# First MoE: transposes of h placed inside the second half's product and inside the down product

### Which function is being tuned?

```python
# N, D, E, F = 3072, 512, 8, 1024
logits = x @ w_gate + modality_bias[modality_id]
e_idx = np.argmax(logits, axis=1)
for e in range(E):
    mask = e_idx == e
    if not mask.any():
        continue
    h = np.maximum(x[mask] @ w1[e], 0.0)
    out[mask] = gate_w[mask, None] * (h @ w2[e])
```

### What does the change do?

The second half of the up product is cut in two. TensorE's order for a tile becomes: 12 matmuls of the first half, 6 of the second, transposes of the first half of h, transposes of the previous y, the other 6 matmuls of the second half, transposes of the next x, 6 down matmuls, transposes of the second half of h, 18 down matmuls with the gate logits where they were. ScalarE's order becomes: relu of the first half, copy of the first transposed half, relu of the second half, copy of the next x, copy of the second transposed half. VectorE's and GpSimd's code is the same as before.

```diff
-            def up_product(t, e):
-
-                pe.wait_ge(x_lo, t + 1)
-                for half in range(2):
-                    cols = slice(half * F // 2, (half + 1) * F // 2)
-                    for c in range(DC):
-                        if half == 0:
-
-                            pe.wait_ge(w1_lo[0], e * WP + c + 1 + WP)
-                        hp = h_ps[half][:]
-                        pe.matmul(hp, xh[:, c, 0:P], w1h[:, c, cols], start=(c == 0), stop=False)
-                        pe.matmul(hp, xh[:, c, 0:P], w1l[:, c, cols], start=False, stop=False)
-                        mm = pe.matmul(hp, xl[:, c, 0:P], w1h[:, c, cols], start=False, stop=(c == DC - 1))
-                    mm.then_inc(h_ready, 1)
+            def up_product(t, e, half, chunks):
+
+                if half == 0:
+                    pe.wait_ge(x_lo, t + 1)
+                cols = slice(half * F // 2, (half + 1) * F // 2)
+                hp = h_ps[half][:]
+                for c in chunks:
+                    if half == 0:
+                        pe.wait_ge(w1_lo[0], e * WP + c + 1 + WP)
+                    pe.matmul(hp, xh[:, c, 0:P], w1h[:, c, cols], start=(c == 0), stop=False)
+                    pe.matmul(hp, xh[:, c, 0:P], w1l[:, c, cols], start=False, stop=False)
+                    mm = pe.matmul(hp, xl[:, c, 0:P], w1h[:, c, cols], start=False, stop=(c == DC - 1))
+                    if c == DC - 1:
+                        mm.then_inc(h_ready, 1)
...
-            def down_product(t, e):
-                for f in range(FC):
+            def down_product(t, e, chunks):
+                for f in chunks:
...
-                    up_product(t, e)
+                    up_product(t, e, 0, range(0, DC))
+                    up_product(t, e, 1, range(0, DC // 2))
                     transpose_h(t, 0)
-
                     pe.wait_ge(y_copied, t + 1)
                     transpose_rows(yt_ps, y_rows, yp_ready)
+                    up_product(t, e, 1, range(DC // 2, DC))
                     pe.wait_ge(gathered, t * 16 + 32)
                     transpose_rows(x_ps, x_rows, xp_ready)
+                    down_product(t, e, range(0, FC // 4))
                     transpose_h(t, 1)
-                    down_product(t, e)
+                    down_product(t, e, range(FC // 4, FC))
...
                     act.activation(h_rows[:, half * F // 2:(half + 1) * F // 2], h_ps[half][:], ACT.Relu
                                    ).then_inc(h_kept, 1)
-                for half in range(2):
+                    if half == 1:
+                        high_x1(t + 1)
                     act.wait_ge(ht_ready, t * 2 + half + 1)
                     act.copy(hh[:, half * FC // 2:(half + 1) * FC // 2, 0:P],
                              ht_ps[half][:].rearrange("p (f n) -> p f n", n=P)).then_inc(h_hi, 1)
-                    if half == 0:
-                        high_x1(t + 1)
```

### What did one profiled run look like?

The page is one execution under the profiler, slowest core; times in us unless marked ns, Lnnn a source line. Parts: engine busy times, 40 slices in busy tenths (PEclk is TensorE's granted clock), DMA queues, the critical chain, the costliest instruction groups (busy, mean ns, idle before and its releaser), DMA issues.

```text
span 1096.9 us, 21645 instructions
## 1 busy us (share of the span) xinstructions
PE 986.5 (90%) x6814; PEld 849.6 (77%) x6815; DVE 473.6 (43%) x1503; ACT 443.1 (40%) x993; POOL 499.9 (46%) x462
## 2 busy tenths in 40 slices
PE   5999999999489999999999996348999999997897
PEld 5898899889378888878888885237778787796896
DVE  3667666676621111132111112676546555551110
ACT  5776767766232222242222232013343333443431
POOL 7454444542143222225222226046696776866751
PEclk9999999999589999999999998559999999998999
DMA  6555556552461111115111110053433343325300
GB/s 143 149 143 148 149 134 158 144 132 70 150 210 48 39 39 39 33 34 189 41 38 39 39 39 29 5 183 110 178 107 105 129 151 141 107 106 181 136 29 29
DMA packets 55698, 111.66 MB, mean 102 GB/s; under 512 B 7472, under 2 KB 23984, under 8 KB 55664
## 3 DMA queue, kind: packets, MB, share of 16 engines
q1 hardware_dynamic: 46528, 84.10, 25.7%
q0 software_dynamic: 9136, 27.12, 7.1%
HBM read 91.42 MB, written 19.78 MB: 101 GB/s over the span
## 4 chain that ended last, share of the span: by engine, by line
PE 74%; DVE 6%; issue 5%; POOL 4%; DMA 4%; DVEq 3%; ACT 3%; POOLq 1%; ACTq 0%; SPq 0%
PE ps_bank L859 5%; PE ps_bank L994 4%; PE ps_bank L1010 4%; PE ps_bank L841 4%; PE ps_bank L843 4%; PE ps_bank L842 4%; PE ps_bank L860 4%; PE ps_bank L861 4%; PE ps_bank L1012 4%; PE ps_bank L1011 4%; PE ps_bank L731 3%; PE ps_bank L996 3%; PE ps_bank L995 3%; PE ps_bank L720 3%; PE ps_bank L748 3%
## 5 line engine op out<-in xcount | busy, mean ns | idle before, releaser
L1470 DVE TENSOR_TENSOR sb_hl<-ps_bank,sb_hh 128x512 fp32r<-128x512 f32 x52 | 35.6, 685 | 226.9 <-ACT sb_hh L1123 226.9
L1053 ACT ACTIVATE sb_probs<-sb_masked,sb_neg_max 128x260 f32<-128x260 f32 (+1 forms) x192 | 94.3, 492 | 66.0 <-DVE sb_neg_max L1253 62.6
L512 POOL TENSOR_TENSOR sb_kl<-sb_k_raw,sb_kh 128x768 fp32r<-128x768 f32 x32 | 58.6, 1831 | 119.9 <-ACT sb_kh L1066 119.7
L597 POOL TENSOR_TENSOR sb_w2l<-sb_w_raw,sb_w2h 128x1024 fp32r<-128x1024 f32 x44 | 106.1, 2428 | 5.2 <-DMA sb_x_in<-x_rows,sb_gather_at 2.6
L994 PE MATMUL ps_bank<-sb_xh,sb_w1h 128*128 128x384 f32 x256 | 94.3, 368 | 0.6 <-DVE sb_xl L1526 0.6
L649 POOL TENSOR_TENSOR sb_w1l<-sb_w_raw,sb_w1h 128x1024 fp32r<-128x1024 f32 x32 | 76.1, 2401 | 39.4 <-ACT sb_w1h L1104 39.2
L1253 DVE CUSTOM_DVE_ANT_0 sb_masked<-ps_bank,sb_mask 128x260 f32<-128x260 f32 (+1 forms) x192 | 75.7, 400 | 33.4 <-PE ps_bank L720 31.1
L859 PE MATMUL ps_bank<-sb_w2h,sb_hh 128*128 128x512 f32 x208 | 86.2, 414 | 3.7
L996 PE MATMUL ps_bank<-sb_xh,sb_w1l 128*128 128x384 f32 x256 | 86.6, 338 | 0.0
L995 PE MATMUL ps_bank<-sb_xl,sb_w1h 128*128 128x384 f32 x256 | 86.6, 338 | 0.0
L841 PE MATMUL ps_bank<-sb_w1h,sb_xh 128*128 128x512 f32 x208 | 82.9, 398 | 3.5 <-DVE sb_w1l L1459 1.8
(11 more groups left out here) (305 smaller groups left out, 2523.9 us busy)
## 6 DMA issues: line engine op xcount, KB each, us to landing
sb_w_raw<-w1b SPq DMA_DIRECT2D x8, 2048.0 KB, 8.7
sb_w_raw<-w2b SPq DMA_DIRECT2D x8, 2048.0 KB, 11.1
sb_q_raw<-qT SPq DMA_DIRECT2D x64, 192.0 KB, 3.5
sb_k_raw<-kT SPq DMA_DIRECT2D x64, 192.0 KB, 3.7
sb_v<-v_tiles SPq DMA_DIRECT2D x32, 192.0 KB
x_rows<-sb_x_pair SPq DMA_DIRECT2D x16, 384.0 KB, 3.6
sb_w_raw<-w1a SPq DMA_DIRECT2D x3, 2048.0 KB, 9.1
sb_w_raw<-w2a SPq DMA_DIRECT2D x3, 2048.0 KB, 9.9
```

### What were the times without the change?

| what | value |
|---|---|
| time, median of 3 runs | 1097.84 us |
| span of the profiled execution | 1096.9 us |
| first matmul of the first MoE's products (L841) | 306.6 us |
| last matmul of L859 | starts at 675.4 us |
| TensorE busy over the span | 986.5 us (90%) |
| L1470 (`hl`), idle of VectorE before it | 226.9 us, for `sb_hh` of L1123 |
| granted TensorE clock, 430 to 570 us and 570 to 680 us | 1.00 and 1.00 |

### What happened to the run time?

Faster: a run takes 0.87% less time than it did.

| what | before | after |
|---|---|---|
| median | 1098.61 us | 1089.39 us |
| ratio, with 95% interval | | 0.9913, 0.9898 to 0.9928 |
| span of the profiled execution | 1096.9 us | 1087.5 us |
| steady tile of the first MoE | 13.97 us | 13.66 us |
| last tile of an expert, first tile of the next | 14.53, 15.47 us | 14.19, 15.17 us |

The first row is of the four runs of each. One of the four before took 2398.46 us and has no part in the ratio; the other three took 1097.07 to 1099.38 us, with a median of 1097.84. The change made the kernel 0.87% faster by the ratio; the medians in the table are 9.2 us apart, and 8.5 us with 1097.84 in place of 1098.61. The length of a tile is the distance between the starts of the first up matmuls of two tiles.

The account below looks back on a forecast made before the run. The prediction took TensorE to bound the first MoE: 26 tiles x 0.41 = 10.7 us gained, some tenths perhaps kept by GpSimd's chain, so 1097.8 - 10.4 = 1087.4 us, range 1085.5 to 1092.

Parts of the forecast that it names:

- TensorE bounds the stage: First MoE: a tile takes 13.97 us, almost gap-free at full granted clock, with one wait at the first down matmul.
- splitting the groups of transposes adds nothing: Second MoE, four transposes between matmuls, nothing to wait for: the stretch takes 0.67 us, so splitting should add nothing.
- The gain of a tile, put at 0.41 us: First MoE, last four transposes to second down matmul: about 0.41 us of 1.08 is waiting, exposed weight load included.
- ScalarE's new order makes room for the first half's copy: First MoE tile: first half's relu ends about 3.5 us, transposes at 4.1; low part ready about 6.1, read 6.8.
- the second split: First MoE tile: second half's relu ends at 7.1 us, transposes at 8.1; low part at 10.1, read at 10.7.
- the sum: First MoE: 26 tiles x 0.41 = 10.7 us gained; with tenths kept back, 1097.8 - 10.4 = 1087.4 us.
- the expert changes keep the gain: Tiles at an expert's start: w1's low part follows VectorE's keeping of the logits, which also moves earlier by 0.41 us.
- The tenths that GpSimd's chain was to keep: At an expert's start or end, GpSimd's chain may keep some tenths of a us of the gain.
- there is no new wait: First MoE tile: 6 matmuls (1.36 us) or more between each producer and its reader, so no new wait found.
- The way to the other side: ScalarE's fixed order: late relu or copy waits of 0.6 us at two places per tile, 1118 us; slower by over 2%: 0.02.

### Why was the prediction nearly right, and where a term was mis-sized?

The prediction was 1087.4 us (1085.5 to 1092) and the measured time 1089.39 us.

The main cause of the outcome: before the change, TensorE stood still once in every one of the first MoE's 26 tiles, because the first down matmul needs the low part of the first half of h. The weight load waited for 0.38 us, and with the load's own exposed time the stretch was 0.41 us longer than without a wait. The low part comes out of a chain: relu of the half, transposes, ScalarE's copy, VectorE's subtraction. In the trace of before this wait stands 26 times in the stage; in that of after it doesn't occur. With only the first half's transposes moved ahead of six up matmuls, and ScalarE's order changed to match, the kernel took 1089.64 us, as the whole change does (1089.39 us), and a tile 13.63 us against 13.97 before and 13.66 with the whole change.

Point by point:

- That TensorE bounds the stage and this wait is the only one in a steady tile: right. The tile went from 13.97 to 13.66 us and the wait is gone.
- That splitting the groups of transposes adds nothing: right only for the stretch that it was read from, four transposes and the two matmuls behind them, up to the start of the second. That is 0.67 us at each of the splits after. The next five intervals between matmuls took mostly 1.15 to 1.16 us, in this kernel and in all others measured, where five at the full pace of 0.2267 us take 1.13. So a split with six matmuls behind it costs 0.02 to 0.03 us, and the change has two more of them.
- The gain of a tile, put at 0.41 us: the mis-sized term. It was 0.31 us, so 26 tiles gave 8.1 us and not 10.7. The 0.41 us of waiting did go. About 0.08 us came back as a slower pace of matmuls: the 26 intervals that lie between and behind the transposes took 6.00 us, where 0.2267 each would be 5.89; before the change 22 such intervals took 5.02 us, 0.03 over that pace. Some 0.05 us of the 0.08 are the intervals behind the two splits, and 0.03 to 0.04 are the last eleven intervals of the tile, behind the gate logits: 2.53 us against 2.50 before. The other 0.02 us are the groups themselves (0.44 us each between matmuls, 0.435 back to back) and rounding.
- What makes the pace change is open. Neither the number of splits nor the order of the instructions alone settles it: with three up matmuls put between the transposes of the first half and those of the previous y, one split more than in the change, the last eleven intervals took 2.49 us and a tile 13.61 us. In the kernel of the change itself they took 2.49 us in one tile, the one in which TensorE had just waited for x, and 2.53 us in the steady ones. In those of the change (456.56 to 459.09 us) VectorE was busy for 0.13 us, ScalarE not at all, GpSimd for 0.98 us, and the DMA engines moved 2 GB/s. In the faster ones GpSimd was busy for 0.98 us too, VectorE for 0.12 us and the others not at all, so the other engines' work doesn't tell the two apart.
- That ScalarE's new order makes room for the first half's copy: right. With ScalarE's old order and TensorE's new one the kernel took 1133.9 us in one run, since the copy of the first transposed half sat behind the second relu and the first down matmul waited 1.45 us.
- That the second split (the second half's transposes behind six down matmuls) takes part in the gain was implied, as the sum didn't tell the parts apart. It takes none. Alone, with everything else as before, it made the kernel slower: 1110.54 us against 1098.44. The group that it moves had been covering part of the wait. In the whole change the wait is gone already, and leaving the split out, with the other groups back to back, changed the time by less than the runs differ (1089.64 against 1089.39 us).
- That the expert changes keep the gain: right. The last tile of an expert and the first of the next took 14.19 and 15.17 us against 14.53 and 15.47. The tenths that GpSimd's chain was to keep are one wait of 0.4 us for gathered x, which cost 0.1 us.
- That there is no new wait: right for the steady tile. Beside the one for x, the transposes of the stage's first tile waited once, for 0.3 us, for the first relu.
- Luck: in the profiled executions (9.4 us apart) 0.48 us in the first tile and 1.48 us in the second MoE came from the clock, which was at its low level for a shorter time; 0.52 us went the other way ahead of the stage. They aren't the gain that the sum was made of, and they hid part of the miss. An estimate by the tiles alone, 1098.4 - 8.1 = 1090.3 us, also lies in the range.
- The way to the other side, two new waits of 0.6 us per tile from ScalarE's fixed order: it didn't come. The slack of the first half's low part was forecast as about 0.7 us (ready at 6.1, read at 6.8) and measured as 0.67 us; that of the second half as 0.6 us, and measured as 0.69 us.

### What carries over to other kernels?

When an engine is almost gap-free, look at the one wait in its steady loop and put independent work between the makers and the reader of what it waits for; the length of the chain from first maker to reader (here 2.04 us) says how much has to stand between. Then reorder the engines on that chain to match, since an in-order engine that sits in front of a later item holds the earlier one back. Test each part alone: a part can be harmless in the whole change and harmful by itself, where it moves the very work that was filling the gap.

### What did the runs show of the hardware?

How long TensorE stays at its low clock after a wait differed between two executions of the same code: the second MoE is the same in both kernels. In its seventh expert TensorE waits for gathered rows and then runs down matmuls at 1.2 GHz (0.43 us apart) until the clock is granted in full, 2.4 GHz (0.23 us apart). The granted clock was 0.50 from 1039.07 to 1044.67 us before and from 1031.10 to 1033.72 us after, and 1.00 in the 4.6 us of matmuls ahead of either wait. Timeline before, then after:

```profile
1039.07 1.11 PE L820 MATMUL ps_bank<-sb_ident,sb_rows_in 128*128 128x128 f32 x4 [4.07 <-DMA sb_rows_in<-y_rows,sb_slots_i]
...
1044.24 0.63 PE L1012 MATMUL ps_bank<-sb_w2h,sb_hl 128*128 128x512 f32 x1
1044.67 0.51 PE L1010 MATMUL ps_bank<-sb_w2h,sb_hh 128*128 128x512 f32 x1
1045.02 0.40 PE L1011 MATMUL ps_bank<-sb_w2l,sb_hh 128*128 128x512 f32 x1
```

```profile
1031.10 1.12 PE L820 MATMUL ps_bank<-sb_ident,sb_rows_in 128*128 128x128 f32 x4 [4.03 <-DMA sb_rows_in<-y_rows,sb_slots_i]
...
1033.30 0.63 PE L1012 MATMUL ps_bank<-sb_w2h,sb_hh 128*128 128x512 f32 x1
1033.72 0.47 PE L1013 MATMUL ps_bank<-sb_w2l,sb_hh 128*128 128x512 f32 x1
1034.03 0.39 PE L1014 MATMUL ps_bank<-sb_w2h,sb_hl 128*128 128x512 f32 x1
```

After waits of 4.07 and 4.03 us, nine down matmuls ran slowly in one execution and four in the other, 5.60 us at half clock against 2.62. Half of the 3 us more at half clock, about 1.5 us, is the 1.48 us between them. The Trainium skill, "TensorE: Matmul & The Clock Gate", section "HAM oscillation — how this bites in real kernels", says that a wait for DMA between bursts of matmuls can send the clock back to its cold level; both traces agree, with a granted clock of 0.50 behind waits of about 4 us. The same page, section "What's actually happening", says that the number of cold matmuls varies from run to run; the traces agree with nine against four here. For a change worth 0.9% of the time this matters: these two profiles differ by 1.48 us here for a reason outside the change, and seven runs of the kernel before lay between 1097.73 and 1100.14 us.

The other observation is the pace of matmuls with the same shapes and operands: the last eleven intervals of a tile took 2.49 us in the kernel with one split more and 2.53 us in that of the change, at a granted clock of 1.00 in both. They took 2.49 us in one tile of the kernel of the change too, with the same instructions as in its other tiles. From its timeline, the start of the first and the end of the last of these intervals in the tile in which TensorE waited for x:

```profile
513.38 0.39 PE L860 MATMUL ps_bank<-sb_w2l,sb_hh 128*128 128x512 f32 x1
...
515.87 0.39 PE L840 MATMUL ps_bank<-sb_w1h,sb_xh 128*128 128x512 f32 x1
```

So the pace isn't fixed by which instructions run; what happened shortly before has a part in it. No run here tells the cause.
